# The first expert layer in 32-row units over four column strips, with late scatters

## The edit

Units of the first layer have 32 rows, and both products run over four column strips instead of two; hidden rows come in one piece instead of two. Four partial results are folded in three VectorE steps. The result is copied to a buffer of its own (yout) and scattered with the log rows one unit later; the last unit has its own identifiers and log row. x's region in SBUF, free after the router, becomes a fifth weight slot. ScalarE issues the store of the gates, behind seven squares, instead of SP. Sorting tables are sized for up to 81 units instead of 45.

```diff
-    UNIT = [P // 2, P]
+    UNIT = [P // 4, P]
-    NB = 4
+    NB = 5
...
+        homes = [w[:, n, :] for n in range(NB - 1)] + [over_x]
...
+            sp.wait_ge(x_stored, X_STORES)
+            sp.wait_ge(r_turned, G * KC)
+            sp.wait_ge(r_squared, J)
             load_weights(sp, 0, NB - 1)
-                sp.wait_ge(r_summed[l], 1)
-                sp.dma_start(x_mid.rearrange("(j p) c -> p j c", p=P)[:, :, C:C + 2], gate_pairs[:, :, :]).then_inc(gates_stored, 16)
...
                         gather_next(u + 1)
-
-                        pool.wait_ge(this_set[l], u + 1)
-                        pool.wait_ge(y_kept[l], u + 2)
-                        take_waits(pool)
-                        scatter_rows(out if l else x_mid[:, :], (yrow if l else yrow_wide)[0:UNIT[l], :], this_ids[0:UNIT[l], :], y_stored[l], N if l else NP2)
                         if l == 0:
 
                             pool.wait_ge(z_kept, u + 2)
                             take_waits(pool)
-                            scatter_rows(lg_mid[:, :], lrow[0:UNIT[0], :], past_ids[0:UNIT[0], 0:1], z_stored, NP2)
+                            scatter_rows(x_mid[:, :], yout[0:UNIT[0], :], past_ids[0:UNIT[0], 0:1], rows_stored, NP2)
+                            scatter_rows(lg_mid[:, :], lrow[0:UNIT[0], :], past_ids[0:UNIT[0], 0:1], rows_stored, NP2)
...
                 if l == 0:
-                    square_rows(4, 12)
+                    square_rows(4, 11)
+                act.wait_ge(r_summed[l], 1)
+                act.dma_start(x_mid.rearrange("(j p) c -> p j c", p=P)[:, :, C:C + 2], gate_pairs[:, :, :]).then_inc(gates_stored, 16)
...
+                def fold_strips(u):
+
+                    dve.wait_ge(y_done[0], u + 1)
+                    dve.wait_ge(y_moved, u + 1)
+                    nc.vector.tensor_tensor(y_high, y_ps[0:P // 2, :], y_high, ALU.add).then_inc(y_folded[0], 1)
+                    dve.wait_ge(y_folded[0], u + 1)
+                    nc.vector.tensor_copy(y_fold, y_high[UNIT[0]:2 * UNIT[0], :]).then_inc(y_folded[1], 1)
+                    dve.wait_ge(y_folded[1], u + 1)
+                    nc.vector.tensor_tensor(y_fold, y_high[half, :], y_fold, ALU.add).then_inc(y_folded[2], 1)
...
                     with dve.Fori(0, total) as u:
-                        nc.vector.tensor_copy(this_ids[half, :], ids[0][half, ds(u + 1, 1)]).then_inc(this_set[0], 1)
-                        dve.wait_ge(this_set[0], u + 1)
 
                         dve.wait_ge(x_shifted, u + 1)
                         dve.wait_ge(xrow_loaded[0], (u + 2) * 16)
                         nc.vector.tensor_copy(xnext[half, :], xrow[half, :]).then_inc(x_copied, 1)
...
+                        wait_products(u)
+                        dve.wait_ge(rows_stored, u * 32 + LG_STORES)
+                        nc.vector.tensor_copy(past_ids[half, :], ids[0][half, ds(u, 1)])
+                        nc.vector.tensor_copy(lrow[half, E:E + 1], yss[half, :])
+                        nc.vector.tensor_copy(yout[half, :], yrow_wide[half, :])
+                        nc.vector.tensor_copy(lrow[half, 0:E], z_ps).then_inc(z_kept, 1)
+
+                        fold_strips(u)
...
-                        dve.wait_ge(y_stored[0], (u + 1) * 16)
...
+                    M, FK = UNIT[0], F // K
                     pe.wait_ge(x_kept[0], u + 1)
+                    for c in range(KC):
+                        for a in range(K):
+                            last = nc.tensor.matmul(h0_ps[a * M:(a + 1) * M, :], xT[:, c, 0:M],
+                                                    w1_sb[n][:, c, a * FK:(a + 1) * FK], start=c == 0, stop=c == KC - 1)
+                    last.then_inc(hidden[0], 1)
...
+                    for f in range(FC // K):
+                        for a in range(K):
                             last = nc.tensor.matmul(y_ps[a * M:(a + 1) * M, :], hT0[:, f, a * M:(a + 1) * M],
+                                                    w2_sb[n][:, a * (FC // K) + f, :], start=f == 0, stop=f == FC // K - 1)
                     last.then_inc(y_done[0], 1)
```

More of the change, by code:

```diff
@@ L85, in attention_and_two_routed_ffns @@
         x = sb("x", [P, J, C])
-        w = sb("w", [P, NB, 2 * KC * F])
-        w1_sb = [w[:, n, 0:KC * F].rearrange("p (c f) -> p c f", c=KC) for n in range(NB)]
-        w2_sb = [w[:, n, KC * F:2 * KC * F].rearrange("p (c f) -> p c f", c=FC) for n in range(NB)]
+        w = sb("w", [P, NB - 1, 2 * KC * F])
+        over_x = x[:, :, :].rearrange("p j c -> p (j c)")
+        homes = [w[:, n, :] for n in range(NB - 1)] + [over_x]
+        w1_sb = [homes[n][:, 0:KC * F].rearrange("p (c f) -> p c f", c=KC) for n in range(NB)]
+        w2_sb = [homes[n][:, KC * F:2 * KC * F].rearrange("p (c f) -> p c f", c=FC) for n in range(NB)]
         free = [0]
@@ L95, in in_w @@
             assert free[0] <= 2 * KC * F
-            return w[:, NB - 1, free[0] - width:free[0]]
+            return w[:, NB - 2, free[0] - width:free[0]]
         raw = [[in_w(NT * 2 * D).rearrange("p (i c) -> p i c", i=NT) for _ in range(3)] for _ in range(2)]
@@ L167, in attention_and_two_routed_ffns @@
         ids = [sb(f"ids{n}", [P, MAXUS[n] + 3], u32) for n in range(2)]
-        blocks1 = sb("blocks1", [P, MAXU])
+        id_blocks = sb("id_blocks", [P, max(MAXUS)])
+        lrow_last = sb("lrow_last", [P, E + 1])
+        past_last = sb("past_last", [P, 1], u32)
         gates1 = sb("gates1", [P, 2])
@@ L182, in attention_and_two_routed_ffns @@
         hT = pr[:, RW + KC * U:RW + (KC + FC) * U].rearrange("p (c n) -> p c n", c=FC)
-        h_row = pr[:, RW + KC * U:RW + KC * U + F // 2]
-        hT0 = pr[:, RW + KC * U + F // 2:RW + (KC + FC) * U].rearrange("p (c n) -> p c n", c=FC // 2)
+        K = P // UNIT[0]
+        h_row = pr[:, RW + KC * U:RW + KC * U + F // K]
+        hT0 = pr[:, RW + KC * U + F // 2:RW + KC * U + F // 2 + F // K].rearrange("p (c n) -> p c n", c=FC // K)
         at0 = RW + (KC + FC) * U
-        y_high = pr[0:UNIT[0], at0:at0 + C]
-        blocks = [pr[:, at0 + C + MAXUS[0] + 1:at0 + C + 2 * MAXUS[0] + 1], blocks1[:, :]]
+        y_high = pr[0:P // 2, at0:at0 + C]
         yrow = flat[:, 0:C]
         yrow_wide = flat[:, 0:RW]
-        xres = flat[:, RW:2 * RW]
-        xnext = flat[:, 2 * RW:3 * RW]
+        yout = flat[:, RW:2 * RW]
+        xres = flat[:, 2 * RW:3 * RW]
         t_flat = t_both[:, :, :, :, :].rearrange("p t i h d -> p (t i h d)")
@@ L194, in attention_and_two_routed_ffns @@
         lgT = t_flat[:, 0:2 * C].rearrange("p (a n) -> p a n", a=2)
-        at1 = at0 + C + 2 * MAXUS[0] + 1
+        at1 = at0 + C
+        xnext = pr[:, at1:at1 + RW]
         ones = pr[:, at1:at1 + P]
         lgr = pr[:, at1 + P:at1 + P + J * EW].rearrange("p (j e) -> p j e", j=J)
-        yT = t_flat[:, 0:C].rearrange("p (c n) -> p c n", c=KC)
-        ysq = t_flat[:, C:2 * C]
-        over_x = x[:, :, :].rearrange("p j c -> p (j c)")
+        yT = t_flat[:, 0:KC * UNIT[0]].rearrange("p (c n) -> p c n", c=KC)
+        ysq = t_flat[:, 2 * P:2 * P + C]
+        y_fold = t_flat[0:UNIT[0], 2 * P + C:2 * P + 2 * C]
         def half_words(t, at, j, n):
@@ L209, in attention_and_two_routed_ffns @@
         for l in range(2):
-            home = [t_flat, flat, flat] if l == 0 else [over_x] * 3
+            home = [t_flat, t_flat, flat] if l == 0 else [t_flat, flat, flat]
             ends_at = 0
@@ L213, in attention_and_two_routed_ffns @@
                 if n and home[n] is not home[n - 1]:
-                    ends_at = 0
+                    ends_at = RW if l else 0
                 table, ends_at = half_words(home[n], ends_at, J, width)
@@ L248, in attention_and_two_routed_ffns @@
         z_ps = pC[0:UNIT[0], 0:E]
[L249 to L254, removed]
+        h0_ps = pS[:, 0:F // K]
+        hT0_ps = pS[:, 1024:1024 + F // K]
+        waits_taken = {nc.tensor.engine: sem("pe_waits_taken"), nc.gpsimd.engine: sem("pool_waits_taken")}
         pool_chain = sem("pool_chain")
@@ L324, in attention_and_two_routed_ffns @@
         y_moved = sem("y_moved")
-        y_folded = sem("y_folded")
+        y_folded = [sem(f"y_folded{n}") for n in range(3)]
         tables_set = sem("tables_set")
@@ L336, in attention_and_two_routed_ffns @@
         x_shifted = sem("x_shifted")
-        y_stored = [sem(f"y_stored{n}") for n in range(2)]
+        y_stored = sem("y_stored")
         next_set = [sem(f"next_set{n}") for n in range(2)]
-        this_set = [sem(f"this_set{n}") for n in range(2)]
+        this_set = sem("this_set")
+        last_named = sem("last_named")
         y_turned = sem("y_turned")
@@ L345, in attention_and_two_routed_ffns @@
         z_kept = sem("z_kept")
-        z_stored = sem("z_stored")
+        rows_stored = sem("rows_stored")
         NS = NT - 1
@@ L417, in attention_and_two_routed_ffns @@
         PARTS = 4
-        FIRST_PARTS = (NB - 1) * PARTS
+        FIRST_PARTS = (NB - 2) * PARTS
         X_STORES = NP // 2 * 16
@@ L430, in load_weight_part @@
```

(109 more changed lines are left out.)

30 lines of the change are left out of this document (6 added, 24 removed).

## The computation

```python
local = softmax(causal(q @ k.T / 8)) @ v
mem_out = (phi(q) @ M_prev) / (phi(q) @ z_prev)        # phi(x) = elu(x) + 1
x = g * mem_out + (1 - g) * local                      # as (2304, 512)

# first expert layer: only rows with a positive skip score
rows = x @ w_skip > 0
e = argmax(x @ w_gate); gate = max softmax(x @ w_gate)
x[rows] += gate * (relu(x[rows] @ w1[e]) @ w2[e])

# second expert layer: every row, cosine router
logits = normalize(x) @ normalize(expert_emb).T / tau
e = argmax(logits); gate = max softmax(logits)
out = gate * (relu(x @ w1b[e]) @ w2b[e])
```

## Baseline

| what | value |
|---|---|
| time, median of 3 runs (lowest to highest) | 758.95 us (758.37 to 760.04) |
| profiled execution, its time; its span | 762.22 us; 760.5 us |
| busy: PE, PEld, ACT, DVE, POOL | 684.1, 484.4, 261.9, 253.4, 139.8 us |
| granted TensorE clock, mean | 0.944 |
| first layer's units in the trace | 10 (320 first-product matmul records, 32 a unit) |
| weight loads after the third expert's, first part issued at | 296.4, 310.9, 320.9, 331.7, 343.5, 353.9, 384.4, 405.2 us |
| lg_mid read back, landed; second layer's first gather landed | 407.6 us; 426.2 us |

### Its profile

The page is one execution under the profiler, slowest core; times in us unless marked ns, Lnnn a source line. Parts: engine busy times, 40 slices in busy tenths (PEclk is TensorE's granted clock), DMA queues, the critical chain, the costliest instruction groups (busy, mean ns, idle before and its releaser), DMA issues.

```text
span 760.5 us, 13800 instructions
## 1 busy us (share of the span) xinstructions
PE 684.1 (90%) x4974; PEld 484.4 (64%) x4975; DVE 253.4 (33%) x755; ACT 261.9 (34%) x713; POOL 139.8 (18%) x139
## 2 busy tenths in 40 slices
PE   6999999999998939889871699999999999999993
PEld 3666666766766626655541576776776776776771
DVE  4667667666765651222125201000100100100100
ACT  4766666676673462322231011111111111111110
POOL 4121222222210011321220111111111111111111
PEclk9999999999998958999895599999999999999998
DMA  6456566566321613899467111100288601011000
GB/s 127 112 146 159 145 181 161 149 173 167 115 63 43 214 7 131 320 390 381 151 227 226 31 33 37 41 28 28 77 324 321 239 28 34 22 41 35 27 28 13
DMA packets 108921, 98.36 MB, mean 129 GB/s; under 512 B 76568, under 2 KB 81704, under 8 KB 108880
## 3 DMA queue, kind: packets, MB, share of 16 engines
q1 hardware_dynamic: 102240, 86.94, 36.2%
q0 software_dynamic: 5152, 10.58, 4.6%
q10 hardware_dynamic: 1488, 0.30, 0.2%
HBM read 89.82 MB, written 12.48 MB: 135 GB/s over the span
## 4 chain that ended last, share of the span: by engine, by line
PE 81%; DMA 9%; DVE 4%; issue 2%; ACT 2%; POOLq 0%; DVEq 0%; ACTq 0%; POOL 0%
PE out_ps L1414 19%; PE pS L1401 16%; PE out_ps L1249 7%; PE ring L1222 6%; PE pS L1188 6%; PE ring L1401 5%; PE out_ps L1445 4%; DMA probs<-x_mid,next_ids 4%; PE pS L1208 2%; PE ring L1260 2%; PE ring L1372 2%; DMA x_mid<-pT,this_ids 2%; PE pS L1425 2%; PE ring L1169 1%; DMA x_mid<-gate_pairs 1%
## 5 line engine op out<-in xcount | busy, mean ns | idle before, releaser
L1414 PE MATMUL out_ps<-w,probs 128*128 128x512 f32 x352 | 154.7, 592 | 0.0
L1401 PEld LDWEIGHTS pS<-probs,w 128*128 128x128 f32 x1056 | 123.7, 195 | 11.5 <-issue 10.0
L1401 PE MATMUL pS<-probs,w 128*128 128x128 f32 x1056 | 124.0, 278 | 1.0 <-ACT probs L766 1.0
L1414 PEld LDWEIGHTS out_ps<-w,probs 128*128 128x128 f32 x352 | 65.2, 190 | 73.7 <-issue 73.7
L802 ACT ACTIVATE probs<-pS 128x256 f32<-128x256 f32 x66 | 25.4, 385 | 236.0 <-PE pS L1401 236.0
L692 ACT COPY pT<-ring 128x384 f32<-128x384 f32 (+2 forms) x128 | 58.1, 494 | 71.3 <-PE ring L1222 70.5
L1144 DVE TENSOR_SCALAR pT<-out_ps,this_gate 128x512 f32<-128x512 f32 x22 | 16.5, 751 | 185.7 <-PE out_ps L1414 185.7
L611 POOL DMA_INDIRECT probs<-x_mid,next_ids x34 | 34.9, 1025 | 189.6 <-PE ring L1372 142.9
L716 ACT ACTIVATE probs<-pS,nmax 128x128 f32<-128x128 f32 (+3 forms) x128 | 66.3, 533 | 3.8 <-DVE nmax L918 2.7
L918 DVE TENSOR_REDUCE nmax<-pS 128x2 f32<-128x256 f32 (+1 forms) x64 | 51.3, 822 | 45.0 <-PE pS L1196 34.9
L1249 PE MATMUL out_ps<-pT,w 128*64 128x128 f32 (+3 forms) x896 | 60.6, 271 | 0.8 <-DVE w L909 0.8
(11 more groups left out here) (220 smaller groups left out, 756.0 us busy)
## 6 DMA issues: line engine op xcount, KB each, us to landing
w<-in_moe_w_dram SPq DMA_DIRECT2D x128, 512.0 KB, 7.5
x_mid<-x SPq DMA_DIRECT2D x8, 640.0 KB, 5.9
w<-in_q_dram SPq DMA_DIRECT2D x32, 128.0 KB, 2.4
w<-in_v_dram SPq DMA_DIRECT2D x32, 128.0 KB, 2.5
w<-in_k_dram SPq DMA_DIRECT2D x30, 128.0 KB, 2.5
probs<-x_mid,next_ids POOLq DMA_INDIRECT x34, 3.4
w<-in_q_dram SPq DMA_DIRECT2D x16, 32.0 KB, 2.6
w<-in_v_dram SPq DMA_DIRECT2D x16, 32.0 KB, 2.4
```

What stands on the lines that cost most here:

```text
L1401: last = nc.tensor.matmul(h_ps[f // 2][:, f % 2 * U:(f % 2 + 1) * U], w1_sb[n][:, c, f * P:(f + 1) * P], xT[:, c, :], start=c == 0, stop=c ...
L1414: last = nc.tensor.matmul(y_ps[:, :], hT[:, f, :], w2_sb[n][:, f, :], start=f == 0, stop=f == FC - 1)
```

## Forecast, written ahead of the run

It took a ring of hand-overs, no engine, to bound the first expert layer. Twelve periods of 7.9 us (95 against 98.0 us), start 2.5 us later, end 1.5 us saved: 2 us less, 757 us, range 743 to 772.

## Measured

Change in run time: +0.77%.

The changed kernel took 765.09 us (median of 4 runs, 762.82 to 766.73) beside 758.91 us for the kernel before: a ratio of 1.0077, 95% interval 1.0049 to 1.0106. It is slower by 6.2 us.

The account below looks back on a forecast made before the run.

Parts of the forecast that it names:

- the ring: First expert layer: hand-overs through a result scatter (6.50 us), residual copy and gather (5.43 us), 10.9 us per 64-row unit.
- a second ring: First layer after the change: copies 0.9, issue about 2.2, log-row scatter 5.2 us, together 8.3 us while weights stream.
- Thirteen units, out of 12 to 16: First layer: predicted count of 32-row units, one expert having three 64-row units and seven having one.
- Without the stream 7.3 us a unit: First layer without weight loads: TensorE and the folds take 7.3 us, only the second product halving.
- 7.9 us on average over twelve periods, 95 us: First layer, first to last block: twelve periods averaging 7.9 us make 95 us, against 98.0 us before.
- 98.0 us from first to last block before: First layer of the kernel before: time for ten 64-row units, the figure that 95 us was set against.
- The start 2.5 us later: First layer's start: wider sorting tables, gates stored behind seven squares, extra expert's load beside the first gather; about 2.5 us.
- The end saves 1.5 us: First layer's end: the last two log scatters no longer follow each other, saving about 1.5 us.
- The slower side: First layer: 14 or more units, or TensorE's lower clock; 14 at 8.3 us make 770 us; slower had chance 0.40.

## Afterwards

### Why the prediction was wrong, and what sets the time

**The main cause.** The change cuts the first layer into 13 units where there were 10, and three more units cost more than the smaller unit saves, because beside the weight stream a 32-row unit is not bound by its own work. With the stream away it takes 6.2 us; beside it a scatter takes 5.5 us to land instead of 2.3 us, the buffer of the next unit's result may not be filled before that, and the unit takes 8.4 us and more. Of the twelve periods from block to block nine in one trace and ten in the other took 7.9 to 9.8 us. With 64-row units and everything else of the change kept, ten units take 86.9 us from first to last block instead of 96.4 and 99.2 us, bound by TensorE at 9.7 us each with the landings hidden behind it: nine periods of 9.7 us are less than twelve of 8.0 to 8.3 us. That kernel took 753.34 us, 11.1 us less than the changed kernel, and 0.6% less than the kernel before. So the late scatters and the rest of the change were a gain, and the split into 32 rows more than undid it.

**The second part is the start.** The first block came 5.7 us later than before (mean of two traces each: 302.9 against 297.2 us). In the changed kernel the second gather took 10.11 us beside the new slot's load of 4 MB and behind the store of the log rows. Before, it took 5.2 us (second trace) and lay hidden behind the first unit's first product of 5.8 us; with 32 rows that product takes 3.64 us, and TensorE then waits for the gather until 295.28 us. The clock adds a little: it was 0.61 from 296 to 300 us where it had been 1.00 (first traces), and the first unit's second product took 2.56 us instead of 1.92 us at full clock. With the new slot's load issued after the gather, the first block came at 299.1 us and the kernel took 760.85 us, 3.6 us less. It stayed slower than before by 0.27% (0.10 to 0.44%), so the start alone is not the loss.

**The sum by stages**, means of two traces each: first block 5.7 us later; from first to last block 97.8 us against 95.3, 2.5 us more; from the last block to the second layer's first product 29.8 us against 32.6, 2.8 us less; the second layer 331.8 against 331.6 us. Together 5.6 us, beside 6.2 us between the medians.

Step by step, what the prediction of 757 us had said:

- *The scatter's wait leaves the ring, and a second ring, closed by the landing of the late scatters, stays at 8.3 us under the weight stream.* Right: the first eight periods averaged 8.5 and 8.7 us, and with the second layer's loads held back they fell to 6.2 us one unit after the stream had ended. A ring of gathers stands close behind it: without the x_mid scatter the periods still averaged 8.1 us, 7.1 to 7.9 us where TensorE's product behind the gather ran at full clock and 9.1 to 9.3 us where it ran at about half.
- *Thirteen units, out of 12 to 16.* Right, as a pick. The rows read would have allowed 12 to 20: three 64-row units hold up to six of 32 rows, and seven experts with one unit up to two each. In the run the three became six and the seven stayed single.
- *Without the stream 7.3 us a unit, since the first product hardly shrinks.* Wrong: 6.2 us. The 32 weight loads shrank with their columns, from 3.21 to 1.06 us in all, and the first product went from 3.67 to 1.94 us, as the second did from about 3.6 to 1.9 us.
- *7.9 us on average over twelve periods, 95 us.* Mis-sized. With 8.3 and 7.3 us it takes about five quiet periods to make that average; only three were quiet (two in the second trace), and the last one, beside another load, took 9.8 and 9.5 us. The average was 8.0 and 8.3 us, and the stage took 97.8 us instead of 95.
- *98.0 us from first to last block before.* The other half of the same term, and the one that failed most quietly. It was read from one execution whose span of 760.5 us was longer than those of 21 others (753.4 to 760.1 us); a second trace has 92.6 us for the same stage. Against the mean of the two, 95.3 us, the predicted 95 us are no gain at all. With the measured 97.8 us the term that was to bring the gain is 5.5 us off, 2.5 us more instead of 3 us less: 2.7 us by the stage before and 2.8 us by the average period. This is the step on which the forecast of a gain failed.
- *The start 2.5 us later.* Mis-sized: 5.7 us. The extra load was put beside the first gather, but that one took 2.73 us as against 2.70 before; it was the second that it stretched to 10.11 us. That load alone, moved out of the way, gave back 3.8 us of the first block's time (302.9 to 299.1 us).
- *The end saves 1.5 us.* It saved 2.8 us.
- *The slower side: 14 units or more, or TensorE's lower clock in this stage.* It became slower in another way. The kernel had the 13 units of the likeliest case. The clock did fall in this stage, to 0.91 from 300 to 340 us where it had been 1.00 (first traces), but the loaded periods with a product at half clock were no longer than the others; it shows at the start, with 0.6 us in the first unit's second product, and in one later period of the second trace (7.9 us where 6.2 us was usual).

### What to carry to other kernels

A smaller unit pays only where the unit's own work sets the period. If its loop is closed by a transfer's landing beside a weight stream (5.5 us here for 32 rows, 5.2 us for 64 in the kernel before), more units mean more landings, while a unit long enough to cover the landing (9.7 us of TensorE here) hides it for nothing. And before a sum of a few microseconds is built on one trace, see where that execution lies among the timed ones: here a stage of it was 5 us longer than in the next.

### What the runs showed of the hardware that was not expected

Four column strips halved a product that had as many weight loads as before. In both kernels a unit's first product has 32 loads; in the changed one they are 32 columns wide, done within 1.46 us (at 324.46 us in the timeline), where 32 loads of 64 columns had taken 3.23 us (at 326.40 us in the kernel before); the products ended after 1.94 and 3.67 us. The Trainium skill, "TensorEngine Tiling (Array Packing)", section "Key Properties", says that different tiles can load weights and multiply in parallel; that agrees with 1.94 us for the same 32 loads.

A store of 20 KB in pieces of eight bytes, the gates, took 9.46 us behind one expert's load (eight parts of 512 KB) and 22.08 us with ten such parts issued just ahead of it and 16 more while it ran.
